# Splitting the fold's wait in stage 2 and moving one weight load in a one-core FFT and two-MLP kernel

### Which function is being tuned?

```python
def reference(x, moe_w_in, moe_w_out, moe2_w_in, moe2_w_out):
    X = np.fft.fft(x, axis=1)                 # x: (2, 3008, 256) float32
    X = np.fft.fft(X, axis=2).real
    x = X.reshape(6016, 256)
    h = x @ moe_w_in                          # (256, 2048)
    neg, pos = h <= -1, h >= 1
    g = np.where(pos, h, np.where(neg, 0.0, (h + 1) ** 2 / 4))
    x = g @ moe_w_out                         # (2048, 256)
    h = x @ moe2_w_in
    g = np.maximum(0.01 * h, h)
    return g @ moe2_w_out
```

### Which lines change?

Stage 2 waits for the even fold, makes both even products of the half tile, then waits for the odd fold and makes both odd products. The third quarter of the first weights (512 KB) is issued behind tile 0's two loads instead of behind the second quarter.

```diff
@@ sync @@
             load_wi(1)
-            load_wi(2)
             for c in range(NCH):
                 store_first(c)
             sp.wait_ge(first_out, 16 * NCH)
             for q in range(2):
                 load_z(q, q, 0)
+            load_wi(2)
             store_m(0)
             store_stage1(0)
             store_stage1(1)
@@ sync, later tiles @@
-                    sp.wait_ge(z_fold, m - 1)
+                    sp.wait_ge(z_odd, m - 1)
@@ tensor, stage2 @@
-                pe.wait_ge(z_fold, m + 1)
+                pe.wait_ge(z_even, m + 1)
                 pe.wait_ge(z_edge, m + 1)
...
                 for bt in range(2):
-                    even, odd, real = zf[q][:, bt, 0:P], zf[q][:, bt, P:D], tw[q][:, bt, R1:P]
                     grp = q * 2 + bt
-                    mm(p_se[:, grp * R1:(grp + 1) * R1], even, real, start=True, stop=True)
+                    mm(p_se[:, grp * R1:(grp + 1) * R1], zf[q][:, bt, 0:P], tw[q][:, bt, R1:P], start=True, stop=True)
+                pe.wait_ge(z_odd, m + 1)
+                for bt in range(2):
+                    grp, odd = q * 2 + bt, zf[q][:, bt, P:D]
                     last = mm(p_so[:, grp * P:(grp + 1) * P], odd, tw[q][:, bt, :], start=True, stop=True)
@@ vector, fold_z @@
-                nc.vector.tensor_tensor(zf[q][:, :, 1:P], z[q][:, :, 1:P], z[q][:, :, D - 1:P:-1], ALU.add)
+                nc.vector.tensor_tensor(zf[q][:, :, 1:P], z[q][:, :, 1:P], z[q][:, :, D - 1:P:-1],
+                                        ALU.add).then_inc(z_even, 1)
                 nc.vector.tensor_tensor(zf[q][:, :, P + 1:D], z[q][:, :, 1:P], z[q][:, :, D - 1:P:-1],
-                                        ALU.subtract).then_inc(z_fold, 1)
+                                        ALU.subtract).then_inc(z_odd, 1)
```

More of the change, by code:

```diff
@@ L108, in fft_mlp_mlp @@
         zeros_done, first_out = sem("zeros_done"), sem("first_out")
-        x_pad, z_fold, z_edge = [sem("x_pad0"), sem("x_pad1")], sem("z_fold"), sem("z_edge")
+        x_pad, z_even, z_odd, z_edge = [sem("x_pad0"), sem("x_pad1")], sem("z_even"), sem("z_odd"), sem("z_edge")
         st1_done, s1_copied = sem("st1_done"), sem("s1_copied")
```

### Where does the old version spend its time?

One profiled execution on the slowest core, in us unless ns is written; L12 is line 12 of the kernel. 1 busy time (PEld: TensorE's weight loads), 2 busy tenths in 40 slices (PEclk: granted clock), 3 DMA queues, 4 the chain that ended last, 5 costly groups with the idle time before them and its releaser, 6 DMA issues.

```text
span 1005.3 us, 16115 instructions
## 1 busy us (share of the span) xinstructions
PE 997.5 (99%) x6022; PEld 879.1 (87%) x6022; DVE 623.6 (62%) x1099; ACT 614.1 (61%) x1112; POOL 266.5 (27%) x204
## 2 busy tenths in 40 slices
PE   9999999999999999999999999999999999999998
PEld 4677888888898898888888889889889888989998
DVE  1888666666656666665666666665666666566532
ACT  4778666556656656655655655665665665565554
POOL 1123553222222222222222222222222222223220
PEclk9999999999999999999999999999999999999999
DMA  8883110100200100200100010010020010010000
GB/s 230 259 248 110 58 43 7 53 1 6 53 1 7 53 2 6 53 1 1 40 20 1 6 54 1 6 53 2 6 53 1 6 54 1 1 27 1 1 22 17
DMA packets 25260, 39.27 MB, mean 39 GB/s; under 512 B 3439, under 2 KB 16634, under 8 KB 25182
## 3 DMA queue, kind: packets, MB, share of 16 engines
q1 hardware_dynamic: 25182, 38.25, 13.3%
HBM read 25.76 MB, written 12.47 MB: 38 GB/s over the span
## 4 chain that ended last, share of the span: by engine, by line
PE 96%; DVE 1%; DMA 1%; ACT 1%; issue 0%; SPq 0%; ACTq 0%; DVEq 0%
PE p_h L464 25%; PE p_y2a L464 14%; PE p_y2b L464 14%; PE p_eo L464 13%; PE p_y1a L464 13%; PE p_y1b L464 13%; PE p_se L464 1%; PE p_so L464 1%; DVE h L949 1%; DMA alternating_sums<-m_row 1%; DMA x_raw<-x 0%; DMA stage_scratch<-wraw 0%; DVE g_lo L888 0%; DVE e_full L924 0%; DVE h L895 0%
## 5 line engine op out<-in xcount | busy, mean ns | idle before, releaser
L426 POOL TENSOR_TENSOR g_lo<-g,g_hi 128x512 fp32r<-128x512 f32 x176 | 228.6, 1299 | 623.9 <-DVE g_lo L888 621.1
L771 ACT ACTIVATE g<-p_h 128x512 f32<-128x512 f32 (+1 forms) x184 | 109.6, 596 | 329.7 <-PE p_h L464 329.7
L924 DVE SCALAR_TENSOR_TENSOR e_full<-xm,w1m,p_eo 128x256 f32<-128x256 f32 x183 | 87.8, 480 | 314.9 <-PE p_eo L464 314.8
L949 DVE SCALAR_TENSOR_TENSOR h<-a,h 128x512 f32<-128x512 f32 (+1 forms) x192 | 236.6, 1232 | 0.3 <-ACT a L763 0.3
L464 PE MATMUL p_h<-y_hi,wi_hi 128*128 128x512 f32 (+1 forms) x368 | 144.3, 392 | 0.8 <-ACT y_hi L786 0.8
L464 PE MATMUL p_h<-y_hi,wi_lo 128*128 128x512 f32 (+1 forms) x368 | 144.0, 391 | 0.0
L464 PE MATMUL p_h<-y_lo,wi_hi 128*128 128x512 f32 (+1 forms) x368 | 142.2, 392 | 0.0
L757 ACT ACTIVATE a<-h,half 128x512 f32<-128x512 f32 (+1 forms) x192 | 136.9, 713 | 3.1 <-DVE h L895 3.1
L888 DVE TENSOR_TENSOR g_lo<-h,g_hi 128x512 fp32r<-128x512 f32 (+1 forms) x192 | 132.8, 692 | 6.0 <-ACT g_hi L749 4.4
L778 ACT CAST g_hi<-g 128x512 fp32r<-128x512 f32 (+1 forms) x192 | 117.6, 612 | 5.4
L763 ACT ACTIVATE a<-a 128x512 f32<-128x512 f32 (+1 forms) x192 | 119.1, 620 | 0.0
(11 more groups left out here) (126 smaller groups left out, 2058.1 us busy)
## 6 DMA issues: line engine op xcount, KB each, us to landing
z<-stage_scratch SPq DMA_DIRECT2D x24, 256.0 KB, 3.6
out<-y_out SPq DMA_DIRECT2D x42, 128.0 KB, 2.3
x_raw<-x SPq DMA_DIRECT2D x16, 256.0 KB, 5.2
tw<-twid SPq DMA_DIRECT2D x24, 128.0 KB, 3.5
stage_scratch<-s SPq DMA_DIRECT2D x8, 384.0 KB, 3.9
wi_raw<-w_in SPq DMA_DIRECT2D x4, 512.0 KB, 8.1
wo_raw<-w_out SPq DMA_DIRECT2D x4, 512.0 KB, 6.8
wraw<-w_in SPq DMA_DIRECT2D x4, 512.0 KB, 4.7
```

The source lines that it names most:

```text
L426: nc.gpsimd.tensor_tensor(g2_lo[l2 % 2][:, 0:w], g2[l2 % 2][:, 0:w], f32(g2_hi[l2 % 2][:, 0:w]), ALU.subtract).then_inc(g2_lo_done, 1)
L771: nc.scalar.activation(g2[n2 % 2][:, 0:w], h2_bank(n2)[:, 0:w], ACT.Prelu, alpha=0.01).then_inc(g2_done, 1)
L924: nc.vector.scalar_tensor_tensor(e_full[n % 2][:], xm[:], w1m[:, f:f + 1], eo_bank(n)[:, 0:PAIRS], ALU.mult, ALU.add).then_inc(e_done, 1)
L949: nc.vector.scalar_tensor_tensor(h1[m % 4][:, 0:w], a1[m % 2][:, 0:w], 1.0, h1[m % 4][:, 0:w], ALU.min, ALU.max).then_inc(g1_done, 1)
```

### How long did it take before?

| | |
|---|---|
| Median of 3 runs | 1007.36 us (1006.66 to 1008.02) |
| Profiled execution | 1007.11 us, span 1005.3 us |
| TensorE (PE) busy | 997.5 us, 99% |
| VectorE (DVE), ScalarE (ACT) busy | 623.6 us, 614.1 us |
| Idle TensorE, by what ended it | first memset 1.2 us, odd fold of tile 0 (zf) 0.9 us, y_hi 0.8 us, g_lo 0.5 us, batch 1's first rows (x_raw) 0.4 us |
| Granted TensorE clock | 1.0 of full speed |

### What happened to the run time?

The kernel needs nearly the same time, 0.15% more.

The changed kernel took 1008.41 us (median of 21 runs, 1007.43 to 1010.69) against 1007.22 us for the kernel before in the same runs; the ratio is 1.0015 with a 95% interval of 1.0009 to 1.0021. It is slower, by 1.2 us between the two medians and by 1.5 us by the ratio.

A forecast was written before the change was run, and what follows sets the result against it. TensorE was taken to bound the kernel, busy 997.5 of 1005.3 us. Tile 0's gain is swallowed; batch 1's rows, 0.5 to 1.4 us later less a few tenths, decide: about +0.4 us, 1007.8 us, range 1006.5 to 1009.0.

The forecast's parts named there:

- The two even products start earlier and the odd ones follow without a gap, about 0.4 us gained: At tile 0, even products could start near 27.95 us instead of 28.33, odd ones following: about 0.4 us gained.
- This gain is swallowed by the wait for batch 1's rows: At batch 1's first rows, taken up at 37.92 us: tile 0's earlier start is lost in TensorE's wait there.
- Reordering the later half tiles gains nothing: In the later 23 half tiles, no idle time stands before stage 2, so reordering their products gains nothing.
- 512 KB cost 1.4 us of transfer, so the first sums' store and the rows land 0.5 to 1.4 us later: Behind tile 0's rows, the third quarter costs some 1.4 us of transfer; batch 1's first rows move back 0.5 to 1.4 us.
- The emptier queue brings tile 0's rows earlier, which makes up for a few tenths: Ahead of tile 0, 512 KB less queued brings earlier landings, a few tenths; strongest other side: whole 0.85 us gained, 1006.5 us.

### Why was the prediction right about the direction and too small in the size?

The main cause of the outcome: the 512 KB of the third quarter of the weights were moved from the time of stage 1, where TensorE has work of its own until 27.5 us, into the 12 us between tile 0's rows and batch 1's first rows, where the transfer engines already stood at a share of 0.77 (28 to 31 us), 0.88 (31 to 34) and 1.02 (34 to 37), 1 being full. The place that it left stays empty: from 22 to 24 us their share was 0.91 and 0.87 before and is 0.45 and 0.02 after. They push batch 1's rows from 37.92 to 39.71 us, and TensorE, busy almost everywhere else, waits 2.60 us for them instead of 0.36. Against the 2.24 us that this wait grows stand the 0.85 us no longer waited at tile 0: 1.4 us net, beside 1.2 us between the medians. Two runs show the cause. With the load left out altogether the rows came at 37.56 and the kernel took 1006.32 us against 1007.61 for the kernel before (ratio 0.9986, 0.9977 to 0.9995). With those rows issued ahead of three other transfers, and of SyncE's wait for one of them, the wait was gone and the time was 1006.91 us, the same as before (0.9996, 0.9988 to 1.0005); the change as it stands has 1.0015 (1.0009 to 1.0021).

In every execution that was profiled, the moment at which TensorE takes up these rows, and the clock, account for the time to within 0.3 us. The clock's fall, where there was one, cost 1.67 us both times: the first product behind the rows' own and the six that follow came 4.89 us after the rows instead of 3.22.

| Kernel | rows taken up, against 37.92 us | clock fell | time, against 1007.11 us |
|---|---|---|---|
| split of stage 2 alone | +0.81 us | no | +0.94 us |
| load moved alone | +1.76 | no | +1.84 |
| whole change, load behind the first sums' store | +2.08 | no | +2.13 |
| whole change | +1.79 | yes, +1.67 | +3.58 |
| whole change, again | +1.19 | yes, +1.67 | +2.92 |
| whole change without the load | -0.36 | no | -0.39 |
| whole change, batch 1's rows issued earlier | -1.20 | no | -0.95 |

The first row shows how far one landing strays without the moved load: 0.8 us, where the median of that kernel moved by 0.3 us. The repeated run and the one without the load were taken beside runs of the kernel before with a median of 1007.61 us, the others beside 1007.2, so those two rows may be off by some 0.4 us.

Point by point, the steps of the prediction (the first sums are a 2 KB row whose store SyncE waits for before it issues batch 1's rows):

- **The two even products start earlier and the odd ones follow without a gap, about 0.4 us gained.** Right. The split is worth 0.34 to 0.35 us at tile 0: 0.52 instead of 0.86 us from the even fold's start to the first product with the split alone, and 27.59 instead of 27.94 on top of the moved load.
- **This gain is swallowed by the wait for batch 1's rows.** Right. The split alone took 1007.48 us against 1007.21 (1.0005, 0.9996 to 1.0014). TensorE reached those rows sooner, and they came no sooner.
- **Reordering the later half tiles gains nothing.** Nothing contradicts it: that same interval leaves no gain above 0.04% and no loss above 0.14%, and no later wait ahead of stage 2 is listed in either kernel.
- **512 KB cost 1.4 us of transfer, so the first sums' store and the rows land 0.5 to 1.4 us later.** This is the term that was mis-sized. The first store landed after 4.02 us instead of 2.58, 1.44 us more, as worked out. But from that store's issue to the rows' use it took 14.4 us instead of 12.2, which is 2.2 us more (13.9 us, 1.7 more, in the second profile of the changed kernel). In the first profile the delay did not come by the path that was forecast: the rows' own load was issued at nearly the same time (33.66 against 33.73 us) and took 6.01 us instead of 4.15. With the load moved alone it came the other way: the rows were issued at 35.48 and took 4.16 us. The sum stopped at SyncE's first wait and did not follow the bytes through the queue to the transfer that TensorE waits for. And of its own 0.5 to 1.4 us, less a few tenths, it took 0.4, from the lower half, without a reason. Putting the quarter behind the first store shows that the wait for this store is not what counts: it then landed in 1.72 us, the next one in 4.44, and the rows came at 40.00. How the delay is shared between the bytes on the engines and SyncE's waits for small stores behind them was not parted by any run.
- **The emptier queue brings tile 0's rows earlier, which makes up for a few tenths.** The mechanism was right, the size too small: they were issued 1.1 us earlier (23.67 instead of 24.78). Little of it reached SyncE's next steps, since the first sums' store has to wait for ScalarE's copy of the sums, which ends at 25.28; it was issued at 25.30 instead of 25.72, 0.42 us earlier. 2.2 - 0.42 = 1.8 us is the rows' delay seen between the profile before and the one after.
- **The clock was not foreseen.** In both executions of the changed kernel that were profiled (1010.69 and 1010.03 us) the granted clock fell to 0.50, 1.2 GHz, behind the long wait; in the first of them the four records on batch 1's rows took 3.42 instead of 1.98 us. The move alone, in an execution of 1008.95 us, waited 2.51 us and kept its clock at 1.00. The mean granted clock of each run fits this in the main: six of the changed kernel's 21 runs have 0.997 or 0.998 and took 1008.87 to 1010.69 us; the other fifteen have 0.999 or 1.000 and took 1008.83 us or less, but for one of 1010.11 that the clock does not explain. Where in a run the clock fell is known of the profiled ones alone. Such a low mean is not peculiar to the changed kernel: one run of the split alone (1010.32 us, 0.998) and one of the kernel before (1010.49 us, 0.997) have it too.

So the forecast of a small loss, 1007.8 us, held in direction and range, with 1008.41 measured: a loss of 0.4 us was named and one of 1.2 us came between the medians.

Two rules of the Trainium skill bear on this. Its page "DMA: Bandwidth & Descriptors", section "Queues, rings and completion order", says that a transfer's semaphore update lands only after every earlier write of the same DMA engine. The traces are in line with it: the same 2 KB store of sums took 1.72 and 1.86 us to land without the quarter ahead of it and 3.21 to 4.33 us behind it. They do not part this order of writes from the time that the bytes ahead take by themselves. Its page "TensorE: Matmul & The Clock Gate", section "What's actually happening", says that the slow clock is the default and activity lifts it. The trace agrees: 0.50 of the clock behind the idle stretch, 1.00 again from 44 us on, after products without a gap.

What stays open is why the same wait, 2.25 to 2.60 us, costs the clock in some executions and not in others, what made the one slow run at full clock, and whether the small gain that the kernel with earlier rows may have over the one before is real. In the profile of that kernel the chain goes by the first sums, still late (3.21 us to land, 3.35 us to come back), and by GpSimd's making of the second weights' low half, which ends at 38.61 us; TensorE starts its next products at 38.66, so the next wait is there already.

### What carries over to other kernels?

Before a load is moved, follow the queue to the next transfer that the bounding engine waits for and count the bytes ahead of it: moving them out of a stretch where the bounding engine has other work into a nearly full one delays what stands behind them. A start that is won ahead of an engine's next wait is worth nothing until what ends that wait is earlier too. Here the order in which the next needed rows were issued decided, not the fold that the change set out to hide.

### What did the runs show of the hardware that was not expected?

TensorE's granted clock fell to half behind a wait of 2.25 us in one execution and stayed at 1.00 behind one of 2.51 us in another; where it fell, a pair of records that takes 0.86 us at the full clock took 1.71, and the fall cost 1.67 us in all, both times. The landing time of one and the same 2 KB store went from 1.72 to 4.33 us with what was issued ahead of it.
